# Attention stage of a one-core Trainium2 kernel: order of VectorE's work on state and scaled keys, order of the first loads, and a separate PSUM bank for the last chunk

## The diff under test

SyncE issues all loads of the first three chunks ahead, without the weight pieces between them; pieces 0 to 2 follow with pieces 3 to 5. VectorE does `state` and `sdec` ahead of the scaling of the next chunk, and `kt` ahead of `qt`; waits that stood on `kt_done` for both now stand on `qt_done`. The one filler matmul of a chunk moves from behind `turn_y` to the front of `inside`'s wait. For the very last chunk, `inside` and `earlier` write bank 0 (`py_last`) instead of `py`, `inside` comes before `turn_y` of the chunk before, and the check on the smallest decay (`least`) comes earlier on both engines.

```diff
@@ -233,6 +233,7 @@
         pt = ps[:, 3, :]
         pa = [ps[:, 4 + i, :] for i in range(2)]
         py = ps[:, 6, :]
+        py_last = ps[:, 0, :]
         px = ps[:, 7, :]
         seed = ps[:, 0:2, :].rearrange("p a n -> p (a n)")[:, 0:NP * (C + 1)].rearrange("p (j t) -> p j t", t=C + 1)
         pu = ps[:, 2, 0:NP * D].rearrange("p (j d) -> p j d", d=D)
@@ -520,31 +521,45 @@
         def _(sp):
 
             def body(bi, first, last):
-                for c in range(NC):
+                def load_z(n, s, rows):
+                    for a in range(2):
+                        sp.dma_start(zqk[DP * a:DP * a + rows, s, 0], chunk(n, a, rows)[:, 0]).then_inc(z_loaded[s], 16)
+
+                def load_qk(n, s, rows):
+                    for a in range(2):
+                        sp.dma_start(zqk[DP * a:DP * a + rows, s, 1:3], chunk(n, a, rows)[:, 1:3]).then_inc(qk_loaded[s], 16)
+
+                def load_v(n, s):
+                    sp.dma_start(vin[:, s], values(n)).then_inc(v_loaded[s], 16)
+
+                def load_piece(n, c):
+                    sp.dma_start(w_raw[:, piece(n)], wfirst_dram[:, piece(n)]).then_inc(w_stream[c], 16)
+
+                if first:
+                    load_z(0, 0, DP)
+                    load_qk(0, 0, DP)
+                    load_z(1, 1, DP)
+                    load_v(0, 0)
+                    load_qk(1, 1, DP)
+                    load_z(2, 2, DP)
+                    sp.wait_ge(pads_set, 1)
+                    for a in range(2):
+                        sp.dma_start(back[DP * a:DP * a + D, :, 2 * D:2 * D + E], wg_dram.rearrange("(j a d) e -> a d j e", a=2, d=D)[a]).then_inc(wg_loaded, 16)
+                    load_v(1, 1)
+                    load_qk(2, 2, DP)
+
+                for c in range(SLOTS if first else 0, NC):
                     n = bi * NC + c
                     s = c % SLOTS
-                    rows = DP if first and c < SLOTS else D
-                    if not first or c >= SLOTS:
-                        sp.wait_ge(f_done, n - SLOTS + 1)
-                    if not first or c != 1:
-                        for a in range(2):
-                            sp.dma_start(zqk[DP * a:DP * a + rows, s, 0], chunk(n, a, rows)[:, 0]).then_inc(z_loaded[s], 16)
-                    if not first or c >= SLOTS:
-                        sp.wait_ge(kt_done, n - SLOTS + 1)
-                    for a in range(2):
-                        sp.dma_start(zqk[DP * a:DP * a + rows, s, 1:3], chunk(n, a, rows)[:, 1:3]).then_inc(qk_loaded[s], 16)
-                    if first and c == 0:
-                        for a in range(2):
-                            sp.dma_start(zqk[DP * a:DP * a + rows, 1, 0], chunk(1, a, rows)[:, 0]).then_inc(z_loaded[1], 16)
-                        sp.wait_ge(pads_set, 1)
-                        for a in range(2):
-                            sp.dma_start(back[DP * a:DP * a + D, :, 2 * D:2 * D + E], wg_dram.rearrange("(j a d) e -> a d j e", a=2, d=D)[a]).then_inc(wg_loaded, 16)
-
-                    if first and c < 2:
-                        sp.dma_start(vin[:, s], values(n)).then_inc(v_loaded[s], 16)
-                    if not first:
+                    sp.wait_ge(f_done, n - SLOTS + 1)
+                    load_z(n, s, D)
+                    sp.wait_ge(qt_done, n - SLOTS + 1)
+                    load_qk(n, s, D)
+                    if first:
+                        load_piece(n - SLOTS, c - SLOTS)
+                    else:
                         sp.wait_ge(w_first_hi, n - NC + 1)
-                    sp.dma_start(w_raw[:, piece(n)], wfirst_dram[:, piece(n)]).then_inc(w_stream[c], 16)
+                    load_piece(n, c)
             batches(sp, body)
             sp.dma_start(w_raw[:, COL_OUT:COLS], wfirst_dram[:, COL_OUT:COLS]).then_inc(w_out_loaded, 16)
 
@@ -714,10 +729,10 @@
                 act.wait_ge(tanh_done, n + 1)
                 nc.scalar.activation(f_tokens, z, ACT.Copy, bias=0.5, scale=0.5).then_inc(f_done, 1)
 
-            def yT_over(n):
+            def yT_over(n, final=False):
 
                 act.wait_ge(y_done, n + 1)
-                nc.scalar.copy(yT[:].rearrange("p a t -> p (a t)"), py).then_inc(yT_copied, 1)
+                nc.scalar.copy(yT[:].rearrange("p a t -> p (a t)"), py_last if final else py).then_inc(yT_copied, 1)
 
             def y_over(bi, c, n):
 
@@ -779,7 +794,7 @@
                     if splitting:
                         negate_piece(n - PIECE_LAG)
                 if last:
-                    yT_over(n)
+                    yT_over(n, True)
                     y_over(bi, NC - 1, n)
                     for c in range(NC - PIECE_LAG, NC):
                         act.wait_ge(w_stream[c], 16 * B)
@@ -947,8 +962,8 @@
                 dve.wait_ge(qk_loaded[c % SLOTS], bi * (32 * NC // SLOTS) + 32 * (c // SLOTS + 1))
                 dve.wait_ge(b_done, n + 1)
 
+                nc.vector.tensor_tensor(kt[:, c % 2, :, :], zqk[:, c % SLOTS, 2], after[:, :, 1:C + 1], ALU.mult).then_inc(kt_done, 1)
                 nc.vector.tensor_tensor(qt[:, c % 2, :, :], zqk[:, c % SLOTS, 1], b[:, :, 1:C + 1], ALU.mult).then_inc(qt_done, 1)
-                nc.vector.tensor_tensor(kt[:, c % 2, :, :], zqk[:, c % SLOTS, 2], after[:, :, 1:C + 1], ALU.mult).then_inc(kt_done, 1)
 
             def sum_logits(tiles, kept):
 
@@ -972,12 +987,13 @@
                         dve.wait_ge(total_kept, n + 2)
                         dve.wait_ge(lowest_done, bi + 1)
                         nc.vector.tensor_tensor(lowest[:], lowest[:], total[:], ALU.min).then_inc(lowest_done, 1)
+                    if last and c == NC - 1:
+                        dve.wait_ge(lowest_done, B + 1)
+                        nc.vector.tensor_reduce(least[:, 0:1], lowest[:], AX.XY, ALU.min).then_inc(least_set, 1)
                     for a in range(2):
                         dve.wait_ge(a_done, 2 * n + a + 1)
                         nc.vector.tensor_tensor(at[:, a, :, :], pa[a].rearrange("p (h t) -> p h t", t=C),
                                                 causal[:, None, :].to_broadcast([P, NP, C]), ALU.mult).then_inc(at_done, 1)
-                    if more:
-                        scaled(bi + (c + 1) // NC, (c + 1) % NC)
                     if c < NC - 1:
                         dve.wait_ge(u_done, bi * (NC - 1) + c + 1)
                         if c == 0:
@@ -988,10 +1004,9 @@
                         i.then_inc(state_done, 1)
                         dve.wait_ge(state_done, bi * (NC - 1) + c + 1)
                         nc.vector.tensor_tensor(sdec[:, 1 - s], state[:], after[:, :, 0:1].to_broadcast([P, NP, D]), ALU.mult).then_inc(sdec_done, 1)
+                    if more:
+                        scaled(bi + (c + 1) // NC, (c + 1) % NC)
                     if last and c == NC - 1:
-
-                        dve.wait_ge(lowest_done, B + 1)
-                        nc.vector.tensor_reduce(least[:, 0:1], lowest[:], AX.XY, ALU.min).then_inc(least_set, 1)
                         dve.wait_ge(least_turned, 1)
                         real_rows = pt[0:1, 0:P].rearrange("p (a d) -> p a d", d=DP)[:, :, 0:D]
                         nc.vector.tensor_reduce(least[0:1, 1:2], real_rows, AX.XY, ALU.min).then_inc(least_set, 1)
@@ -1226,24 +1241,29 @@
                     i = nc.tensor.matmul(yl[:, j, :], yT[:, j, :], back[:, j, :], start=True, stop=True)
                 i.then_inc(y_turned, 1)
 
-            def inside(n, c):
-
+            def inside(n, c, final=False):
+
+                out = py_last if final else py
+                if not final:
+                    for i in range(FILL):
+                        nc.tensor.matmul(pt[:, 0:P], ident[:], ident[:], start=True, stop=True)
                 pe.wait_ge(at_done, 2 * n + 2)
-                if not isinstance(n, int) or n >= 1:
+                if not final and (not isinstance(n, int) or n >= 1):
                     pe.wait_ge(yT_copied, n)
                 for j in range(NP):
                     for a in range(2):
-                        i = nc.tensor.matmul(py[DP * a:DP * (a + 1), j * C:(j + 1) * C], vin[:, c % SLOTS, 2 * j + a, :], at[:, a, j, :],
+                        i = nc.tensor.matmul(out[DP * a:DP * (a + 1), j * C:(j + 1) * C], vin[:, c % SLOTS, 2 * j + a, :], at[:, a, j, :],
                                              start=(j == 0), stop=(c == 0), skip_group_check=True)
                 return i
 
-            def earlier(n, c, i):
-
+            def earlier(n, c, i, final=False):
+
+                out = py_last if final else py
                 if c > 0:
                     for j in range(NP):
                         for a in range(2):
                             r = slice(DP * a, DP * a + D)
-                            i = nc.tensor.matmul(py[r, j * C:(j + 1) * C], sdec[r, c % 2, j, :], qt[r, c % 2, j, :],
+                            i = nc.tensor.matmul(out[r, j * C:(j + 1) * C], sdec[r, c % 2, j, :], qt[r, c % 2, j, :],
```

(14 more changed lines are left out.)

## What the kernel has to compute

```python
# q, k, v, f_logit: (batch 4, heads 8, sequence 768, head_dim 48)
f = 1.0 / (1.0 + np.exp(-f_logit))
for t in range(S):
    state = f[:, :, t, :, None] * state + np.einsum('bhd,bhe->bhde', k[:, :, t], v[:, :, t])
    y[:, :, t] = np.einsum('bhd,bhde->bhe', q[:, :, t], state)
# x = y as (3072 tokens, 384)
logits = x @ w_gate            # 8 experts, 384 tokens each, greedy by logit
out[mask] = np.maximum(x[mask] @ w1[e], 0.0) @ w2[e]      # hidden width 1024
h = out @ w_in                                            # 384 x 2048
return (h * np.cos(h)) @ w_out
```

## Baseline

| what | value |
|---|---|
| time, median of 3 runs | 861.73 us (860.83 to 863.19) |
| the profiled execution's own time, its span | 858.76 us, 857.0 us |
| first and last start of a masking of scores (`at`, 48 of them) | 12.4 us, 148.1 us |
| VectorE, idle in front of `after` for ScalarE's `f`, from 12 to 150 us | 4.0 us, 4 times, longest 2.9 us |
| the same, idle in front of `after` for VectorE's own `sdec` | 1.5 us, 7 times, longest 0.2 us |
| the same, in front of `at` for scores, and of `after` for GpSimd's `total` | 0.6 us once, 0.6 us once |
| mean granted clock of TensorE | 0.971 |

### One profiled run, no edit

How to read it: one execution, slowest core, us unless ns; L and a number is a source line. 1 busy time by engine, 2 the same in 40 slices (tenths; PEclk the granted TensorE clock), 3 DMA queues, 4 the chain that set the end, 5 groups by cost and what they waited for, 6 DMA issues and landing times.

```text
span 857.0 us, 15447 instructions
## 1 busy us (share of the span) xinstructions
PE 793.5 (93%) x5602; PEld 769.1 (90%) x5602; DVE 495.5 (58%) x992; ACT 464.6 (54%) x864; POOL 98.9 (12%) x161
## 2 busy tenths in 40 slices
PE   4988989577699999999999999999999999999995
PEld 4877778476699999999999999999999999999995
DVE  6999999677425642662555266245516634661662
ACT  3666665444626932872494277249417733852542
POOL 1343001000210111002010201200020120001001
PEclk9999999768799999999999999999999999999998
DMA  8987788930174434171444327143422724160000
GB/s 220 269 239 210 231 228 270 220 63 0 34 171 148 88 79 140 46 148 55 147 73 75 127 73 147 55 147 53 94 91 111 138 62 149 31 116 28 1 1 28
DMA packets 27798, 98.64 MB, mean 115 GB/s; under 512 B 4400, under 2 KB 7472, under 8 KB 25840
## 3 DMA queue, kind: packets, MB, share of 16 engines
q0 software_dynamic: 8480, 40.90, 22.5%
q1 hardware_dynamic: 12656, 46.75, 17.4%
q10 hardware_dynamic: 6624, 10.49, 4.6%
HBM read 88.68 MB, written 9.44 MB: 114 GB/s over the span
## 4 chain that ended last, share of the span: by engine, by line
PE 76%; DVE 7%; ACT 1%; issue 1%; POOL 0%; DVEq 0%; ACTq 0%
PE ps L1401 23%; PE ps L1403 23%; PE ps L1402 23%; PE ps L1326 2%; PE ps L1396 1%; PE ps L1408 1%; DVE junk L1084 1%; DVE after L938 1%; ACT junk L824 1%; DVE b L942 0%; DVE ohl L1163 0%; DVE junk L1063 0%; PE ps L1226 0%; PE ps L1246 0%; DVE at L977 0%
## 5 line engine op out<-in xcount | busy, mean ns | idle before, releaser
L1401 PE MATMUL ps<-m_hi,w_hi 128*128 128x384 f32 x384 | 130.6, 340 | 0.2 <-DVE m_lo L1188 0.2
L1403 PE MATMUL ps<-w_hi,h_lo 128*128 128x384 f32 x384 | 129.7, 338 | 0.0
L1402 PE MATMUL ps<-w_lo,h_hi 128*128 128x384 f32 x384 | 129.3, 337 | 0.0
L1402 PE MATMUL ps<-m_lo,w_hi 128*128 128x384 f32 x384 | 129.0, 336 | 0.0
L1401 PE MATMUL ps<-w_hi,h_hi 128*128 128x384 f32 x384 | 128.9, 336 | 0.0
L1403 PE MATMUL ps<-m_hi,w_lo 128*128 128x384 f32 x384 | 128.9, 336 | 0.0
L1175 DVE SCALAR_TENSOR_TENSOR h_lo<-ps,h_hi 128x384 fp32r<-128x384 f32 x64 | 35.7, 557 | 151.6 <-ACT h_hi L850 151.6
L850 ACT ACTIVATE h_hi<-ps 128x384 fp32r<-128x384 f32 x64 | 31.5, 492 | 145.2 <-PE ps L1403 145.2
L1195 DVE TENSOR_TENSOR h_lo<-turn,h_hi 128x384 fp32r<-128x384 f32 x128 | 70.9, 554 | 57.6 <-ACT h_hi L873 57.6
L883 ACT ACTIVATE turn<-ps,quarter 128x384 f32<-128x384 f32 x128 | 73.8, 577 | 45.8 <-PE ps L1403 45.7
L877 ACT ACTIVATE turn<-turn 128x384 f32<-128x384 f32 x128 | 67.5, 528 | 42.4 <-DVE turn L1205 42.4
(11 more groups left out here) (238 smaller groups left out, 1521.9 us busy)
## 6 DMA issues: line engine op xcount, KB each, us to landing
w_lo<-in_w_dram POOLq DMA_DIRECT2D x16, 1536.0 KB, 11.2
w_raw<-in_w_dram SPq DMA_DIRECT2D x14, 1536.0 KB, 7.0
zqk<-in_zqk_dram SPq DMA_DIRECT2D x42, 192.0 KB, 3.5
w_raw<-in_wfirst_dram SPq DMA_DIRECT2D x24, 256.0 KB, 4.0
w_lo<-in_wfirst_dram POOLq DMA_DIRECT2D x2, 3072.0 KB, 19.3
vin<-in_vpad_dram ACTq DMA_DIRECT2D x22, 256.0 KB, 4.0
x_rows<-y ACTq DMA_DIRECT2D x24, 192.0 KB, 3.4
zqk<-in_zqk_dram SPq DMA_DIRECT2D x42, 96.0 KB, 3.1
```

Source lines behind the costliest of these rows:

```text
L1401: nc.tensor.matmul(out, w[0], x[0], start=first, stop=False)
L1402: nc.tensor.matmul(out, w[0], x[1], start=False, stop=False)
L1403: return nc.tensor.matmul(out, w[1], x[0], start=False, stop=last)
```

## A guess before measuring

VectorE was taken to bound the attention stage, the only one changed. Steady chunks 1.7 plus start 1.7 minus end 0.4 gave 3.0 us, from 861.7 to 858.7 us; 8 times in 10 between 856.2 and 861.8.

## On the chip

New time over old: 0.9957, so close to no change.

The changed kernel takes 856.51 us (median of 6 runs, 854.94 to 861.44), the kernel before 861.78 us (median of 6 runs beside them, 860.83 to 863.48). The ratio is 0.9957, with a 95% interval of 0.9938 to 0.9976: 0.43% or about 3.7 us faster, between 2.1 and 5.3 us. The two medians stand further apart, by 5.3 us; the six runs of the changed kernel scatter over 6.5 us, and the ratio is the figure used here. The profiled execution took 856.52 us, with a span of 854.8 us, against 858.76 and 857.0.

What follows compares the result with a forecast made beforehand.

Steps and rivals of the forecast that it cites:

- the steady chunks: VectorE's scan no longer waits for sdec just ahead: some 0.1 us per chunk, 2.1 over 21 chunks, 1.7 after batch boundaries.
- the start: Chunk 2's gates in time, state waiting for its product; chunk 2's scan at about 16.7 us, not 18.42: 1.7 us gained.
- the end: Last scores behind state and sdec (about 0.65 us), ScalarE's copies and weight piece holding the last yT copy: 0.4 us lost.
- The 0.4 us taken off for the starts of sequences: At batch boundaries, where ScalarE's gates come last, about 0.4 us of the 2.1 us steady gain is lost.
- the separate bank: In the last chunk it saves TensorE about 0.6 us, but ScalarE's copies and weight piece then hold the last yT copy.
- The way to a slower kernel: Six weight pieces within three chunks load DMA, chunks 4 to 6 inputs late, scores wait for state: 864.5 us; slower 0.04.

## Afterwards

### Why the prediction was right, and where its terms were off

The forecast was 858.7 us against 861.7, with a range of 856.2 to 861.8. It came out at 856.51 us, on the forecast side and within the range, with a ratio of 0.9957 (0.9938 to 0.9976), or 3.7 us, where 3.0 were forecast; the medians of the two sets of six runs stand 5.3 us apart. At the attention's end the traces show 3.55 us. That the sum came so close is in part luck: it had 1.2 us too little in the steady chunks and 0.6 us too much at the start.

**The main cause.** VectorE sets the pace of the attention, and what got shorter there is its waiting, not its work (495.5 us busy before, 494.8 after). In the steady chunks it no longer waits at each chunk for the operation that it has just issued: from chunk 3's scan to the last they take 113.97 us, not 116.87. With the scan made to wait again for the product just ahead of it, in front of its other waits, they take 116.73 us, so that 2.76 of the 2.90 us are gone; this kernel took 858.88 us in one run. The start gives 1.14 us more, since chunk 2's gates no longer come late behind weights, and the end takes 0.49 away: 1.14 + 2.90 - 0.49 = 3.55 us, by which the last copy of the attention's result starts earlier (149.19 against 152.74).

The parts are not a sum of independent ones. The new order of loads alone brought that copy 2.41 us forward, and the kernel took 858.96 us; VectorE's order alone gave 0.21 us, loads and order together with the filler matmul left in its old place 0.47 us, and only with that matmul moved as well 3.55 us. With the same wait behind two others, where it costs an unrolled chunk 0.29 us, the copy came 3.75 us later again, at 152.94, and the kernel took 860.13 us, 0.9994 of before (0.9975 to 1.0013). The order and the filler's move without the new loads were not tried.

**The steady chunks: right mechanism, sized too small.** The forecast read from two starts 0.39 us apart that the scan waited for `sdec`, and gave 0.1 us a chunk, 1.7 us in all. Unrolled chunks went from 5.79 to 5.66 us, as forecast. In the looped sequences the wait had cost 0.22 us of idle time more, and chunks went from 5.97 to 5.66; the table of waits had this (1.5 us, 7 times, longest 0.2), and the forecast did not use it. From chunk 3's scan to the last it is 2.90 us. The 0.4 us taken off for the starts of sequences had a right effect and a wrong reason: in the changed kernel VectorE waits for gates nowhere after the first chunk, but there `state` now waits for its product (0.33, 0.16 and 0.27 us), and the three chunks with the gates' wait hardly got shorter (6.14, 6.12 and 6.07 us before; 6.19, 6.01 and 6.04 after).

**The Trainium skill on this wait.** The Trainium skill's page "VectorE: DVE Perf Modes", in its section "The DRAIN you can't avoid", says of a chain of eight copies, with a semaphore behind each or only behind the last, that "the semaphore costs nothing extra here", and its "Rules for kernel authors" advise to save operations, not semaphores. Taken as a rule for the waits of this kernel, that would have left the new order without a gain in steady chunks. The traces differ: with no wait on `qt` the scan starts 0.60 us after it, with that wait as the first of four 0.72, as the third 0.89, all unrolled. The measurement decides.

**The start: the scan right, its price missed.** The forecast had chunk 2's scan at about 16.7 us, with `state` waiting for its product in front of the scaling; it was 16.48, and the gates were in time. The forecast stopped there. In chunk 1 `state` waited again, 0.79 us, and chunk 3's scan was only 1.14 us earlier than before, not the 1.7 of the forecast. With the loads alone, and the scaling still in front of `state`, chunk 3's scan was 2.39 us earlier: the new order, with the filler where it now stands, costs 1.25 us at the start, where TensorE is slow.

**The end: right.** 0.4 us were forecast as given back, from the scores that now stand behind `state` and `sdec`, and because ScalarE's other copies hold the last one. From the last scan to that copy it takes 12.15 us against 11.66: 0.49 us. With the last chunk's products in their old bank and order it was 12.07 us, so the separate bank saved nothing that the end waits for. On TensorE it saved 0.34 us, where the forecast had 0.6, and ScalarE's piece of weights hid that, as forecast.

**The term that was left out: the filler matmul.** The forecast named no effect of it. With it alone back in its old place, the copy came 3.08 us later and the kernel took 860.36 us, 0.9982 of before (0.9967 to 0.9997), nearly as much as the whole gain. On TensorE it is a small thing: in a steady chunk the product for `state` started 0.46 us behind the copy of `ks` before, and starts 0.18 us behind it now. But `state` had just been put right behind the masks, so each delay of its product now counts (1.17 us from chunk 3 on); and at the start the matmul fills the gap in which TensorE would stand for `qt`. The scores took 2.08 us at the start and 1.16 us later, and the change of pace came at 19.0 us with the filler in the gap, at 22.8 us with 0.32 us of idle time in its place. Over all eight traces it came at 22.8 and about 23 us in the two with that gap, and at 17 to 19.4 us in the six without; two of these six have the filler in its old place, so the pace goes with the gap and not with the filler as such. The Trainium skill's page "TensorE: Matmul & The Clock Gate", Part 1, says that the array's default state is throttled and that activity releases it. The durations agree; the granted clock does not show it, it reads 1.00 before and behind the change of pace.

**The way to a slower kernel** was more load on the DMA engines, with late gates. Their busy share between chunk 2's scan and the last went from 0.88 to 0.94, yet VectorE waited for no gates there. It did not happen.

**From the stage to the whole.** At the span's end the traces show 2.2 of the 3.55 us. Routing (last `yT` to the first product of the expert layer) took 85.24 us in the one profile of before, 86.10 after, and 85.8 to 87.2 in six others: the profile of before is the shortest of eight. Why it is short stays open. It is the one in which TensorE's clock fell last, as these lines show (stretch; us and PE busy; granted clock; DMA share; GB/s), before and after:

```profile
150.00:153.00 3.00, 2.69 (x38) 1.00 1.02 209
153.00:156.00 3.00, 1.14 (x8) 1.00 1.04 220
156.00:159.00 3.00, 1.93 (x11) 0.84 1.05 229
```

```profile
150.00:153.00 3.00, 0.95 (x8) 0.83 1.04 218
153.00:156.00 3.00, 2.49 (x10) 0.50 1.07 236
156.00:159.00 3.00, 1.84 (x10) 0.50 1.06 231
```

The fall to half (from 2.4 to 1.2 GHz) came at 158.1 us before and at 152.0 after, by stretches of half a microsecond; in the six other profiles it came between 151.4 and 156.4. But a late fall does not make routing short: with the loads, order and filler of the change and the last chunk as before it fell first of all, at 151.4, and routing took 85.84 us; with VectorE's order alone it fell last of the six, at 156.4, and routing took 87.16. The profile of before, at 858.76 us, lies below every timed run of its kernel, so the difference of two spans probably understates the gain; the 3.7 us of the timed ratio agree with the 3.55 us of the stage, while the 5.3 us between the medians are not explained by it. That the early fall belongs to the change is not shown: with the last chunk as before it fell as early. What sets its moment stays open.

### What to carry to other kernels

On an engine that is never idle, look at the starts and not at the busy time: an operation that waits for the one just ahead of it loses the overlap (0.1 us here) and may lose up to 0.2 us more, by where its wait stands among others and whether it is in a hardware loop. Putting an operation without a dependence in between takes it away; but what then stands first must have its input in time, so the engine that makes this input has to be looked at in the same step. A filler matmul has a place like any other instruction: ahead of a product that someone waits for it costs, in a gap of TensorE it can bring the fast pace earlier, and a change of order can turn one into the other.

### What the hardware showed that I had not expected

- One wait on VectorE's own last operation, in an unrolled chunk: scan 0.60 us after `qt` without it, 0.72 with it as the first of four waits, 0.89 as the third. In the loop: 0.60, 0.87 and 0.78.
- An idle gap of 0.32 us on TensorE near 16.6 us went with a change of pace at 22.8 and about 23 us, in two traces, and its absence with one between 17 and 19.4 us, in six. Between the changed kernel and the one with the filler in its old place this is 1.9 us at the next scan. The granted clock reads 1.00 in these two in all of this stretch, although the same 16 matmuls took 2.08 us in it and 1.16 us later; at the start of an execution the durations have to be read, not that column.
- The parts of this change gave, at the last copy, 0.21 us (order), 2.41 us (loads), 0.47 us (both with the new bank, without the filler's move) and 3.55 us (all).
